# The second half of the first pair in the expert stage: another order of the work on ScalarE and VectorE

**Profile.** How to read it: one execution, slowest core, us unless ns; L and a number is a source line. 1 busy time by engine, 2 the same in 40 slices (tenths; PEclk the granted TensorE clock), 3 DMA queues, 4 the chain that set the end, 5 groups by cost and what they waited for, 6 DMA issues and landing times.

```text
span 495.7 us, 12871 instructions
## 1 busy us (share of the span) xinstructions
PE 479.1 (97%) x4617; PEld 399.3 (81%) x4617; DVE 363.0 (73%) x1027; ACT 346.6 (70%) x765; POOL 97.3 (20%) x226
## 2 busy tenths in 40 slices
PE   6999999999999998999998999999999999999997
PEld 5667777767667643347898999999999999999997
DVE  6777877777787661239989977877687777768783
ACT  4888888897888610009999887767777776777740
POOL 4555544554545404300000000000000000000000
PEclk9999999999999999999999999999999999999999
DMA  7899899874655799994010101010010101001011
GB/s 287 327 346 361 318 333 358 330 287 154 210 197 191 276 363 382 410 410 176 1 45 0 43 3 43 0 42 27 15 42 0 42 0 42 23 20 42 0 44 43
DMA packets 18267, 77.24 MB, mean 156 GB/s; under 512 B 2352, under 2 KB 2864, under 8 KB 14640
## 3 DMA queue, kind: packets, MB, share of 16 engines
q1 hardware_dynamic: 15008, 60.95, 33.2%
q10 hardware_dynamic: 3216, 15.73, 8.3%
HBM read 70.39 MB, written 6.29 MB: 155 GB/s over the span
## 4 chain that ended last, share of the span: by engine, by line
PE 75%; ACT 9%; DVE 6%; DMA 4%; issue 3%; POOL 2%; SPq 0%; DVEq 0%; ACTq 0%; POOLq 0%
PE bank L1787 14%; PE bank L1788 14%; PE bank L1789 14%; ACT probs L1141 6%; PE bank L1433 5%; PE bank L1756 4%; PE bank L1421 4%; DMA wo_raw<-w_out_dram 3%; PE bank L1448 3%; PE bank L1686 3%; PE bank L1453 2%; PE bank L1494 2%; DVE probs L592 2%; PE bank L1473 2%; PE bank L1804 2%
## 5 line engine op out<-in xcount | busy, mean ns | idle before, releaser
L1141 ACT ACTIVATE probs<-probs,nmax 128x232 f32<-128x232 f32 (+1 forms) x192 | 88.6, 463 | 27.8 <-DVE nmax L592 26.7
L1787 PE MATMUL bank<-t_hi,s_hi 128*128 128x256 f32 x352 | 99.0, 281 | 1.0 <-DVE s_lo L958 1.0
L1788 PE MATMUL bank<-t_lo,s_hi 128*128 128x256 f32 x352 | 98.8, 281 | 0.0
L1789 PE MATMUL bank<-t_hi,s_lo 128*128 128x256 f32 x352 | 98.7, 280 | 0.0
L502 POOL TENSOR_SCALAR probs<-probs,rden 128x232 f32<-128x232 f32 (+1 forms) x192 | 82.8, 450 | 79.9 <-DVE rden L601 77.5
L1272 ACT ACTIVATE g_s<-bank 128x1024 f32<-128x1024 f32 x47 | 47.9, 1022 | 29.9 <-PE bank L1756 29.9
L1321 ACT ACTIVATE s_hi<-s 128x512 fp32r<-128x512 f32 x88 | 55.0, 626 | 17.9 <-DVE s L1072 13.9
L1787 PEld LDWEIGHTS bank<-t_hi,s_hi 128*128 128x128 f32 x352 | 66.6, 189 | 1.2 <-DVE s_lo L958 1.2
L1788 PEld LDWEIGHTS bank<-t_lo,s_hi 128*128 128x128 f32 x352 | 66.5, 189 | 0.0
L1789 PEld LDWEIGHTS bank<-t_hi,s_lo 128*128 128x128 f32 x352 | 66.5, 189 | 0.0
L958 DVE TENSOR_TENSOR s_lo<-s,s_hi 128x512 fp32r<-128x512 f32 x88 | 57.1, 687 | 6.8 <-DVE s L1072 3.3
(11 more groups left out here) (216 smaller groups left out, 1031.6 us busy)
## 6 DMA issues: line engine op xcount, KB each, us to landing
qkv_s<-qkv_dram SPq DMA_DIRECT2D x15, 1028.0 KB, 8.1
qkv_s<-qkv_dram SPq DMA_DIRECT2D x16, 704.0 KB, 5.1
w_s<-w_dram ACTq DMA_DIRECT2D x5, 2048.0 KB, 12.5
w_s<-w_dram SPq DMA_DIRECT2D x13, 512.0 KB, 9.6
out_dram<-o_stage SPq DMA_DIRECT2D x22, 256.0 KB, 2.0
wo_raw<-w_out_dram SPq DMA_DIRECT2D x4, 1024.0 KB, 17.8
win<-w_in_dram SPq DMA_DIRECT2D x3, 1024.0 KB, 12.4
w_a<-w_dram SPq DMA_DIRECT2D x5, 512.0 KB, 6.3
```

Source lines behind the costliest of these rows:

```text
L1141: act.activation(probs[:, v % 2, m, a, 0:w], probs[:, v % 2, m, a, 0:w], ACT.Exp, bias=nmax[:, v % 2, m, a:a + 1], scale=-1.0, accum_out=d ...
L1787: pe.matmul(to[n], hi, W_HI[n](at_f), start=(c == 0 and f == 0 and (n in (0, 2, 4, 5) or n == 6 and not more)), stop=False, skip_group_che ...
L1788: pe.matmul(to[n], hi, W_LO[n](at_f), start=False, stop=False, skip_group_check=True)
L1789: last = pe.matmul(to[n], lo, W_HI[n](at_f), start=False, stop=(c == 1 and f == GF - 1), skip_group_check=True)
```

**Old kernel.**

| | before |
|---|---|
| median of the runs | 497.3 us (497.02 to 497.76) |
| the profiled execution's own time | 497.44 us |
| its span in the trace | 495.7 us |
| TensorE matmul busy, share of the span | 479.1 us, 97% |
| VectorE busy | 363.0 us, 73% |
| ScalarE busy | 346.6 us, 70% |
| busy from 264.5 to 277.4 us (12.9 us): matmul, VectorE, ScalarE | 11.43, 12.36, 12.11 us |
| TensorE's waits for other engines, 240 to 284 us | two, 1.0 and 0.5 us |
| the same from 284 us to the end | none listed |
| granted TensorE clock, the whole span | full |

**Computes.**

```python
def _moe2_ref(x, w_in, w_out):          # x: 3072 x 512, w_in: 512 x 2048, w_out: 2048 x 512
    h = x @ w_in
    r = np.maximum(h, 0.0)
    g = r * r
    return (g @ w_out).astype(np.float32)

def reference(...):
    attn_out = _attn_ref(q, k, v, n_global, n_local)     # windowed attention, 4 x 8 x 768 x 64
    x = attn_out.transpose(0, 2, 1, 3).reshape(B * S, H * D)
    x = _moe_ref(x, phi, w1, w2)                         # soft mixture: 8 experts, 32 slots
    return _moe2_ref(x, w_in, w_out)
```

**Change tried.** On ScalarE the half-period between pair 1's two groups is written out: the plain blocks' high half (`a_hi`, G = 3) comes ahead of the rectifying of half 4's first block, the two last high halves of matrix parts are no longer side by side but one ahead of slot 0 and one ahead of slot 1, and slots 1 to 3 stand otherwise among the rectified and squared blocks. On VectorE `prep_second` takes the place of `prep` for G = 3: the low half of matrix part 2 moves from behind slot 0 to behind the sums 2 and 3 and slot 1, and that of part 3 from ahead of slot 3 to behind it, inside `finish`. No instruction that computes is added or taken away.

```diff
--- before.py
+++ after.py
@@ -1032,7 +1032,40 @@
                 slot_low(2, 2)
                 t_low(0, (3,))
 
-            def prep(G, c, done=None, t_lows=False):
+            def prep_second():
+
+                g = g_s[1]
+                a11, a12, a21, a22 = g[:, 0, :, 0:P], g[:, 1, :, 0:P], g[:, 0, :, P:CH], g[:, 1, :, P:CH]
+
+                def made(n):
+                    dve.wait_ge(sums_made, n)
+                    dve.sem_inc(waits_over, 1)
+
+                dve.wait_ge(squared, 8)
+                dve.sem_inc(waits_over, 1)
+                dve.wait_ge(product_done, 17)
+                dve.tensor_tensor(s_32[:, 0, :, :], a21, a22, ALU.add).then_inc(sums_made, 1)
+                high(3, 1)
+                dve.tensor_tensor(a_lo[:, :, :, :], g[:, :, :, 0:P], a_hi[:, :, :, :].bitcast(F32), ALU.subtract)\
+                    .then_inc(lo_done, 1)
+                t_low(1, (1,))
+                dve.wait_ge(product_done, 18)
+                dve.sem_inc(waits_over, 1)
+                made(5)
+                dve.tensor_tensor(s_32[:, 1, :, :], s_32[:, 0, :, :], a11, ALU.subtract).then_inc(sums_made, 1)
+                made(6)
+                slot_low(3, 0)
+                dve.wait_ge(product_done, 19)
+                dve.tensor_tensor(s_32[:, 2, :, :], a11, a21, ALU.subtract).then_inc(sums_made, 1)
+                dve.wait_ge(product_done, 20)
+                dve.sem_inc(waits_over, 1)
+                dve.tensor_tensor(s_32[:, 3, :, :], a12, s_32[:, 1, :, :], ALU.subtract).then_inc(sums_made, 1)
+                made(8)
+                slot_low(3, 1)
+                t_low(1, (2,))
+                slot_low(3, 2)
+
+            def prep(G, c, done=None):
 
                 g = g_s[c]
                 a11, a12, a21, a22 = g[:, 0, :, 0:P], g[:, 1, :, 0:P], g[:, 0, :, P:CH], g[:, 1, :, P:CH]
@@ -1050,8 +1083,6 @@
                 high(G, 1)
                 dve.tensor_tensor(a_lo[:, :, :, :], g[:, :, :, 0:P], a_hi[:, :, :, :].bitcast(F32), ALU.subtract)\
                     .then_inc(lo_done, 1)
-                if t_lows:
-                    t_low(1, (1,))
                 spent(4)
                 dve.sem_inc(waits_over, 1)
                 made(1)
@@ -1061,8 +1092,6 @@
                 made(2)
                 dve.sem_inc(waits_over, 1)
                 slot_low(G, 0)
-                if t_lows:
-                    t_low(1, (2,))
                 spent(5)
                 dve.tensor_tensor(s_32[:, 2, :, :], a11, a21, ALU.subtract).then_inc(sums_made, 1)
                 if done is not None:
@@ -1074,13 +1103,11 @@
                 dve.sem_inc(waits_over, 1)
                 slot_low(G, 1)
                 slot_low(G, 2)
-                if t_lows:
-                    t_low(1, (3,))
-
-            def finish(G, c, done=None, first=False):
+
+            def finish(G, c, done=None, part=None):
                 slot_low(G, 3)
-                if first:
-                    t_low(1, (0,))
+                if part is not None:
+                    t_low(1, (part,))
                 if done is not None:
                     out_12(*done)
                 high(G, 6)
@@ -1092,9 +1119,12 @@
             def pair(k, o, turn, first=False, last=False):
 
                 G = k * 2
-                finish(G, 0, None if first else (k - 1, 1 - o), first)
-                prep(G + 1, 1, t_lows=first)
-                finish(G + 1, 1)
+                finish(G, 0, None if first else (k - 1, 1 - o), 0 if first else None)
+                if first:
+                    prep_second()
+                else:
+                    prep(G + 1, 1)
+                finish(G + 1, 1, part=3 if first else None)
                 out_11(k, o, turn)
                 if not last:
                     prep(G + 2, 0, (k, o, turn))
@@ -1331,7 +1361,7 @@
                 act.wait_ge(product_done, k * 14 + 9)
                 act.activation(post[:, 0, :], bank[4][:, 0:HD], ACT.Copy).then_inc(p1_copied, 1)
 
-            def period(k, c, first=False, more=True, t_highs=False):
+            def period(k, c, first=False, more=True):
 
                 G = k * 2 + c
                 last_high(G, c)
@@ -1340,8 +1370,6 @@
                 if c == 1:
                     copy_p1(k, first)
                 blocks_high(G + 1, 1 - c)
-                if t_highs:
-                    t_high(1, (2, 3))
                 if more:
                     square(G + 2, c, 0)
                 slot_high(G + 1, 0)
@@ -1384,7 +1412,18 @@
             t_high(1, (1,))
             for u in range(2):
                 square(3, 1, u)
-            period(1, 0, t_highs=True)
+            last_high(2, 0)
+            blocks_high(3, 1)
+            relu(4, 0, 0, 1)
+            t_high(1, (2,))
+            slot_high(3, 0)
+            t_high(1, (3,))
+            slot_high(3, 1)
+            square(4, 0, 0)
+            relu(4, 0, 1, 6)
+            slot_high(3, 2)
+            slot_high(3, 3)
+            square(4, 0, 1)
             period(1, 1, True)
             with act.Fori(2, NPAIR - 1) as k:
                 for c in range(2):
```

**Effect.** Run time stayed within half a per cent, down by 0.43%.

The changed kernel takes 495.31 us, the median of 6 runs (495.01 to 495.90), beside 497.35 us for the kernel before on the same chip (6 runs, 497.02 to 498.67). The ratio is 0.9957, 95% interval 0.9945 to 0.9968, so between 1.6 and 2.7 us were gained. The profiled execution took 495.36 us, with a span of 493.6 us where it was 495.7 us.

What follows compares the result with a forecast made beforehand. TensorE was taken to bound the stage, losing about 2.0 us at two waits. Removing the first (0.6 to 0.7 us) and the second (about 1.2 us) was to give 495.5 us, range 494.9 to 496.5.

Steps and rivals of the forecast that it cites:

- The ceiling of 2.0 us: TensorE's two waits in pair 1's second group, 0.63 and 1.14 us, plus about 0.1 us behind each: all that can return.
- the first wait: At the second group's first product, for the plain blocks' low half; exchanging two ScalarE steps takes away about 0.6 to 0.7 us.
- the second wait: At the group's fourth product, for slot 1's low half; a matrix part's low half moved behind it saves about 1.2 us.
- 0.7 us earlier: On VectorE, all work ahead of slot 1's low half comes some 0.7 us earlier, helping it start near 268.2 us.
- That the gains add: In pair 1's second group, the first wait's 0.6 to 0.7 us and the second's about 1.2 us both go.
- Little returns later: Moved low halves of parts 2 and 3, and the next group's plain low half (near 275.1, needed 275.5), come in time.
- The way to a slower end: VectorE's late low halves stall the fifth and seventh products and next group beyond 2.0 us: about 498.3 us; slower, chance 0.03.

**Why the prediction was right, and where a term was off.**

The main cause: TensorE bounds this stage and lost time at only two places, at the first and the fourth product of the second group of seven products that it makes for pair 1 of the tokens. Each time it waited for a low half, the part that VectorE forms by a subtraction after ScalarE has made the high half. The change clears both. The stretch from the last matmul of the group before to the first of pair 2 fell from 13.01 to 11.15 us, the 218.3 us behind it stayed as they were, and the kernel went from 497.35 to 495.31 us (ratio 0.9957, interval 0.9945 to 0.9968).

**The ceiling of 2.0 us** was read from TensorE's starts: 0.75 and 1.26 us apart where 0.12 is normal, so 0.63 and 1.14 us, and 0.1 us behind each where the next matmul starts late. Both distances became 0.12 us. Of the two late restarts one stays: in the changed kernel the first product's second matmul still starts 0.22 us behind the first (264.28 to 264.50), so 0.1 us of the 2.0 is not given back, and 1.86 us came. The prediction took 0.6 to 0.7 us for the first wait and 1.2 us for the second, 1.8 to 1.9 us in all, so its time of 495.5 us does not count on that restart, but it gave no reason for leaving it out. The medians differ by 2.04 us, and their interval, 1.6 to 2.7 us, holds 1.86 as well; the two profiled executions differ, besides the 1.86 us, by 0.22 us ahead of the changed part, for which no cause was sought.

**The first wait** is for the low half of the plain (unsummed) blocks. The change makes their high half on ScalarE ahead of rectifying another block instead of behind it. It was said that the low half would be ready at about 264.4 us as TensorE arrives at 264.5. In the changed kernel it ended at 264.21 and TensorE started at 264.28, both 0.2 us earlier with the whole trace, and the margin was 0.07 us. With this exchange alone undone in the changed kernel a wait of 0.48 us returned and the stretch grew by 0.64 us.

**The second wait** is for the low half of slot 1, one of the sums of blocks. It was said that it would start near 268.2 us, with the low half of matrix part 2 (a sum of blocks of the output matrix) moved from ahead of it to behind it and all else ahead of it 0.7 us earlier, and that it would end 0.3 us ahead of its use. The mechanism held, and the margin was 0.32 us. The two terms, though, do not give 268.2: 270.40 less 1.1 and 0.7 is 268.6, which would end at 269.3, just behind its use at 269.2. It started at 268.14, or 268.36 on the clock of the trace before, which runs 0.22 us later. What was missing from "0.7 us earlier" is the move of slot 0's high half on ScalarE, ahead of a matrix part's high half and of a square: it took 0.26 us off the time from VectorE's sum to slot 0's low half (1.09 us before, 0.83 us after). The exchange itself brought 0.65 us (the plain low half started at 263.86 before and at 262.99 after, 0.22 us of it the whole trace's). With the matrix part's low half alone put back a wait of 0.72 us appeared and the stretch grew by 0.96 us; with VectorE's new order and ScalarE's old one the second wait was gone and the stretch was 1.14 us shorter than before, because there TensorE still came late, behind the first wait, and slot 1's low half ended 0.06 us ahead of its use.

**That the gains add**, as the prediction summed them, holds only for the change as a whole. The exchange on ScalarE, made alone in the kernel before, brought nothing: ratio 0.9997 (0.9986 to 1.0008), a stretch of 13.01 us as before, and a second wait of 1.49 us where it had been 0.99. The low half of slot 0 hung on a high half that ScalarE made no earlier than before (2.2 us behind the last matmul of the group before, in both), so TensorE, started earlier, waited longer. The same exchange is worth 0.64 us once slot 0's high half stands earlier and the matrix part's low half stands behind slot 1. The prediction named "all ahead of it some 0.7 us earlier" as if it followed from the exchange; this run showed that the exchange does not do it alone. The exchange with VectorE's new order, but without the other moves on ScalarE, was not tried. An estimate from the run with VectorE's order alone: its slot 0's low half already waited 0.40 us for ScalarE and slot 1's ended 0.06 us ahead of its use, so a TensorE that comes 0.63 us earlier would find it late by nearly as much, and the exchange would again bring next to nothing.

**Little returns later** held: the low halves of matrix parts 2 and 3, moved back, ended at 269.97 and 272.31 us, ahead of their products at 271.06 and 273.89, and the next group's plain low half ended at 274.98 us (273.76 plus 1.22), 0.33 us ahead of its use at 275.31. The way to a slower end, VectorE packed so tightly that later low halves stall TensorE, did not come about.

The Trainium skill's page "PSUM — Partial Sum Buffer", section "Engine vs sequencer instructions", says that the queues of ScalarE and VectorE are strictly first in, first out. The trace of the kernel with the exchange on ScalarE alone agrees: VectorE sat idle for 1.05 us, from 267.75 us, ahead of slot 0's low half, although what stood next in its program, the low half of a matrix part, could have run: ScalarE had finished the last of the high halves of matrix parts by 267.30 us.

**What to carry to other kernels.**

Where one engine bounds a stage, list the few places at which its starts stand further apart than normal: what they lose together is the ceiling of any reordering on the engines that feed it. Then follow each wait back through every queue on the way, since an in-order queue makes an urgent operation wait for the one ahead of it; here a 1.22 us subtraction that was not yet needed cost 0.96 us. Clearing only the first of two waits on one chain can be worth exactly nothing, so judge such moves together and compare the length of the touched stretch, which is steadier than the whole time.

**What the runs showed of the hardware that was not expected.**

A low half that comes just in time still costs about 0.1 us on TensorE without a wait being listed. In the changed kernel the plain low half ended 0.07 us ahead of its product's start; the product's first weight load and first matmul then start together, and only afterwards do loads lead again. The load itself reads the high half, done at 262.70 us (261.66 plus 1.04); what it waits behind is the program's wait for the low half, which stands ahead of the whole product although only the product's third matmul reads it. Putting that wait later was not tried. The timeline of the weight loads:

```profile
264.05 0.19 PEld L1828 LDWEIGHTS bank<-t_hi,s_lo 128*128 128x128 f32 x1
264.27 0.19 PEld L1826 LDWEIGHTS bank<-wo_hi,a_hi 128*128 128x128 f32 x1
264.38 0.19 PEld L1827 LDWEIGHTS bank<-wo_lo,a_hi 128*128 128x128 f32 x1
```

The load at 264.05 is 0.11 us ahead of its matmul (264.16), the one at 264.27 only 0.01 us ahead (264.28), and the next matmul starts 0.22 us later instead of 0.12. The same 0.22 us follows the first matmul of slot 1's product in the kernel with VectorE's new order alone, where that slot's low half ended 0.06 us ahead of it, and 0.21 us stand behind the first product's start (266.07 to 266.28) in the kernel with the exchange alone, where the margin was 0.06 us too. It does not stand at slot 1's product in the changed kernel, where the margin was 0.32 us. Where TensorE did wait for the plain low half, before the change, it started 0.04 us after that half's end (263.86 plus 1.23, start at 265.13), so a margin of 0.06 or 0.07 us is hardly any. The Trainium skill's page "TensorE: Matmul & The Clock Gate", section "Step-by-step: what each phase is for", says that weight loads are pulled ahead of matmuls in flight; the 0.11 us of lead that the trace shows agrees. That the lead is lost because the load stands behind the wait is a reading of these rows; no run here isolates it.
